# Products of the expert vectors spread over two groups, and a shorter string of dummy matmuls at the turn

**Trace summary.** One profiled execution on the slowest core, in us unless ns is written; L12 is line 12 of the kernel. 1 busy time (PEld: TensorE's weight loads), 2 busy tenths in 40 slices (PEclk: granted clock), 3 DMA queues, 4 the chain that ended last, 5 costly groups with the idle time before them and its releaser, 6 DMA issues.

```text
span 1218.8 us, 29243 instructions
## 1 busy us (share of the span) xinstructions
PE 1191.5 (98%) x11548; PEld 1090.4 (89%) x11548; DVE 696.1 (57%) x1539; ACT 498.6 (41%) x1143; POOL 579.4 (48%) x590
## 2 busy tenths in 40 slices
PE   6899999999999999999999999999999999999997
PEld 2669999999999999999999999999968899989996
DVE  5665566766566666656666665653564945555000
ACT  5644433343443334344433434442214444444443
POOL 5773334333343434324343432322337877777764
PEclk9999999999999999999999999999989999999999
DMA  7451011001111111110111111002016431443110
GB/s 225 113 170 29 24 40 30 30 30 30 36 29 36 30 30 29 30 43 24 34 30 32 27 30 36 8 22 88 31 34 234 140 127 57 156 165 107 45 39 1
DMA packets 48247, 74.76 MB, mean 61 GB/s; under 512 B 7797, under 2 KB 36789, under 8 KB 48116
## 3 DMA queue, kind: packets, MB, share of 16 engines
q1 hardware_dynamic: 41396, 61.82, 15.7%
q0 software_dynamic: 6720, 11.07, 3.0%
HBM read 61.59 MB, written 12.65 MB: 61 GB/s over the span
## 4 chain that ended last, share of the span: by engine, by line
PE 91%; DVE 3%; DMA 2%; ACT 1%; issue 1%; POOL 1%; SPq 1%; POOLq 0%; DVEq 0%
PE ps L1330 27%; PE ps L1345 13%; PE ps L1569 6%; PE ps L1585 6%; PE ps L1195 3%; PE ps L1574 3%; PE ps L1290 3%; PE ps L1589 3%; PE ps L1299 3%; PE ps L1220 3%; PE ps L1212 3%; PE ps L1223 2%; PE ps L1350 2%; PE ps L1599 2%; PE ps L1297 2%; PE ps L1267 2%
## 5 line engine op out<-in xcount | busy, mean ns | idle before, releaser
L440 POOL TENSOR_TENSOR gl<-sg,gh 128x256 fp32r<-128x256 f32 x144 | 108.2, 751 | 392.1 <-ACT gh L994 392.0
L1330 PE MATMUL ps<-xh,wgh 128*128 128x256 f32 x864 | 263.7, 305 | 0.0
L1330 PE MATMUL ps<-xl,wgh 128*128 128x256 f32 x864 | 243.4, 282 | 0.0
L1330 PE MATMUL ps<-xh,wgl 128*128 128x256 f32 x864 | 242.7, 281 | 0.0
L664 DVE TENSOR_TENSOR MP<-ps,mE 128x512 f16<-128x512 f32 x126 | 87.1, 691 | 153.2 <-PE ps L1212 150.3
L1330 PEld LDWEIGHTS ps<-xh,wgh 128*128 128x128 f32 x864 | 163.7, 189 | 7.9 <-issue 7.0
L1330 PEld LDWEIGHTS ps<-xl,wgh 128*128 128x128 f32 x864 | 164.2, 190 | 0.0
L1330 PEld LDWEIGHTS ps<-xh,wgl 128*128 128x128 f32 x864 | 163.6, 189 | 0.0
L990 ACT ACTIVATE sg<-ps 128x256 f32<-128x256 f32 x144 | 55.4, 385 | 262.0 <-PE ps L1330 262.0
L947 ACT CAST Xs<-ps 128x512 f16<-128x512 f32 x126 | 73.6, 584 | 142.1 <-PE ps L1220 142.1
L1345 PE MATMUL ps<-woh,gh 128*128 128x392 f32 x288 | 108.9, 378 | 1.2 <-POOL gl L440 1.2
(11 more groups left out here) (215 smaller groups left out, 2637.2 us busy)
## 6 DMA issues: line engine op xcount, KB each, us to landing
W<-w_dram SPq DMA_DIRECT2D x16, 1536.0 KB, 10.4
betaT<-betaT_dram SPq DMA_DIRECT2D x48, 128.0 KB, 3.0
kin<-kv_dram SPq DMA_DIRECT2D x24, 192.0 KB, 2.6
kqT<-qT_dram SPq DMA_DIRECT2D x48, 96.0 KB, 2.6
vin<-kv_dram SPq DMA_DIRECT2D x24, 192.0 KB, 2.4
x_dram<-x2r SPq DMA_DIRECT2D x24, 192.0 KB, 2.0
woT<-woT_dram SPq DMA_DIRECT2D x1, 2304.0 KB, 9.0
stage<-w_gate_dram SPq DMA_DIRECT2D x6, 384.0 KB, 9.4
```

The costliest lines, as they stand in the source:

```text
L440: pool.tensor_tensor(gl[n % 2][:, :], gp[n % 2][:, :], gh[n % 2][:, :].bitcast(F32), ALU.subtract).then_inc(gl_ok, 1)
L1330: mm = pe.matmul(ps[n % 2][:, kind * TB:(kind + 1) * TB], w[:, kind, a, cs], v[m % 2][:, a, :], start=(a == 0 and x == 0), stop=(a == KT - ...
```

**Timings so far.**

| | before |
|---|---|
| profiled execution | 1220.51 us, span 1218.8 us |
| TensorE matmul busy | 1191.5 us (98%) |
| VectorE, ScalarE, GpSimd busy | 696.1, 498.6, 579.4 us |
| chain that ended last | TensorE 91% |
| TensorE busy in 20 to 40, 40 to 60 us | 19.70, 16.87 us |
| ScalarE busy in 20 to 40, 40 to 60 us | 14.39, 12.05 us |
| GpSimd busy in 20 to 40, 40 to 60 us | 17.35, 13.43 us |
| granted TensorE clock, mean | 0.995 |

**Task.**

```python
for t in range(S):                                   # S = 768, B = 4, H = 8, D = 48
    y[:, :, t] = einsum('bhd,bhde->bhe', q[:, :, t], state)
    v_old = einsum('bhde,bhd->bhe', state, kt)       # kt: normed key
    state = state + bt * einsum('bhd,bhe->bhde', kt, vt - v_old)
x = y as 3072 rows of 384
gate = 1 / (1 + exp(-(x @ w_gate)));  val = x @ w_val    # 384 -> 1536
x = (gate * val) @ w_out                                 # 1536 -> 384
logits = normed(x) @ normed(expert_emb).T / tau          # 8 experts
expert_idx = argmax(logits);  gate_w = softmax(logits)[expert_idx]
out[mask_e] = gate_w * (maximum(x[mask_e] @ w1[e], 0) @ w2[e])   # 384 -> 1024 -> 384
```

**Modification.** In the first group, products 3 to 8 leave the waits of the levels, which get dummies instead. Product 3 stands in the place of the six dummies at the end of the first group, products 4 to 8 and the transposes of the expert vectors stand in the second group. All three chunks now use one PSUM bank, so each chunk waits for ScalarE's copy of the one before. At the turn 20 dummies follow the table instead of 36, and piece 5 of the first expert's weights is split before the last gated product of the last step, instead of after the gates.

```diff
@@ -845,6 +845,8 @@
                 gated(n + 4)
             if settled(s) is not None:
                 gate_c(settled(s))
+            if s == NS - 1:
+                split_piece(5)
             if g is not None:
                 residual(g, 0)
                 residual(g, 1)
@@ -872,7 +874,7 @@
                     x_low(cg)
                 if l == 6:
                     scaled_transposed(s + 1)
-                    if s == 0:
+                    if s == 1:
                         expert_weights()
             residual(s, 0)
             residual(s, 1)
@@ -925,7 +927,7 @@
         gate_c(last)
         gate_d(last)
 
-        for c in range(5, WC // PIECE):
+        for c in range(6, WC // PIECE):
             split_piece(c)
         for e in range(1, E):
             split_expert(e)
@@ -975,7 +977,7 @@
 
         def expert_product(c):
             act.wait_ge(wet_ps, c + 1)
-            nc.scalar.copy(woeT[:, c * 512:(c + 1) * 512], (ps[0], pD, ps[0])[c][0:E, :]).then_inc(wet_ok, 1)
+            nc.scalar.copy(woeT[:, c * 512:(c + 1) * 512], ps[0][0:E, :]).then_inc(wet_ok, 1)
 
         def weight_high(n):
             act.wait_ge(w_in[n % NST], 16 * (n // NST + 1))
@@ -1082,6 +1084,8 @@
             else:
                 expert_transposed()
                 weight_high(0)
+            if s == 1:
+                expert_product(1)
             first_inverse(s, 0)
             if cg is None:
                 expert_product(0)
@@ -1094,11 +1098,11 @@
                     x_high(cg)
                 if l == 5:
                     keys_transposed(s + 1)
-                if cg is None and l in (2, 3):
-                    expert_product(l - 1)
-                elif cg is None:
+                if s == 1 and l == 2:
+                    expert_product(2)
+                if cg is None and l in (1, 4, 5, 6):
                     weight_high(max(1, l - 2))
-                elif l > 2:
+                elif cg is not None and l > 2:
                     weight_high(6 * s + l - 1)
             if cg is None:
                 weight_high(5)
@@ -1361,8 +1365,8 @@
                 pe.wait_ge(en_ok, 1)
                 pe.wait_ge(wot_in, 16)
             if a == 0:
-                wait(pe, wet_ok, c - 1)
-            mm = pe.matmul((ps[0], pD, ps[0])[c][0:E, :], enT[:, a, :], woT[:, a, c * 512:(c + 1) * 512], start=(a == 0), stop=(a == KT - 1))
+                wait(pe, wet_ok, c)
+            mm = pe.matmul(ps[0][0:E, :], enT[:, a, :], woT[:, a, c * 512:(c + 1) * 512], start=(a == 0), stop=(a == KT - 1))
             if a == KT - 1:
                 mm.then_inc(wet_ps, 1)
 
@@ -1480,7 +1484,11 @@
             gram(s, 1)
             if cg is not None:
                 weights_w(cg)
-                warm(4, pC)
+                if s == 1:
+                    expert_product(4)
+                    expert_product(5)
+                else:
+                    warm(4, pC)
             else:
                 expert_transposes()
                 warm(5, pC)
@@ -1489,7 +1497,10 @@
             if cg is not None:
                 outputs_y(cg, 0)
                 outputs_y(cg, 1)
-                warm(6, pC)
+                if s == 1:
+                    expert_product(6)
+                else:
+                    warm(6, pC)
             else:
                 expert_product(1)
                 expert_product(2)
@@ -1497,26 +1508,20 @@
             if cg is not None:
                 outputs_y(cg, 2)
                 outputs_y(cg, 3)
-            else:
-                expert_product(3)
             for l in range(1, LEVELS):
                 half_masked(s, l, 0)
                 half_masked(s, l, 1)
                 if l == 5:
-                    if cg is None:
-                        pe.wait_ge(wet_ok, 2)
                     key_transposes(s + 1)
-                elif cg is None and l < 4:
-                    expert_product(2 * l + 2)
+                elif s == 1 and l < 3:
+                    expert_product(6 + l)
                 else:
                     warm(2, pA)
                 half_products(s, l, 0)
                 half_products(s, l, 1)
-                if cg is None and l < 3:
-                    expert_product(2 * l + 3)
-                elif cg is None and l == 5:
+                if s == 1 and l == 5:
                     expert_weights()
-                elif l == 1:
+                elif l == 1 and cg is not None:
                     state_update(cg)
                 elif l == 3 and cg is not None:
                     y_transposes(cg)
@@ -1530,7 +1535,10 @@
             half_inverse(s, 0)
             warm(1, pA)
             half_inverse(s, 1)
-            warm(6, pA)
+            if s == 0:
+                expert_product(3)
+            else:
+                warm(6, pA)
 
         for s in range(NS):
             if s == LAG:
@@ -1543,7 +1551,7 @@
         wait(pe, gp_ok, NSTEP)
         warm(42)
         pe.wait_ge(tab_ok, 1)
-        warm(36)
+        warm(20)
         wait(pe, pay_ok, NM)
         pe.transpose(ps[4][0:NG, 0:P], gate[:, :, :].rearrange("p b c -> p (b c)"), mI[:, :]).then_inc(gT_ps, 1)
         warm(10)
```

**Effect.** Run time stayed within half a per cent, down by 0.44%.

The changed kernel takes 1213.32 us (median of 6 runs, 1212.47 to 1215.15), the kernel before 1218.09 us (6 runs, 1216.74 to 1220.18): ratio 0.9956, 95% interval 0.9945 to 0.9967, so 4.8 us faster. The prediction was 1213.7 us.

The account below looks back on a forecast made before the run. The prediction took TensorE's in-order stream, in the opening and at the turn between the expert layers, to bound the kernel. Opening -1.5, turn -2.6 and +0.1 gave -4.0 us: 1213.7 us, range 1211.0 to 1216.8.

Parts of the forecast that it names:

- First group: Opening, first group: levels 1 to 3 give back about 1.2 us each, later levels limit this; gain put at 2.5 us.
- holds the later levels: Opening, first group: ScalarE's copies and weight casts hold levels 4 to 6 at about 2 us each.
- the cap: Opening, first group: GpSimd's low parts, ready only a little before the residual, cap the gain at 2.5 us.
- nothing is gained ahead of level 1: Opening, first group: product 3 and level 1 gain nothing, as VectorE works on the next group's norms until the first masks.
- Second group: Opening, second group: two products (1.88 us), one in level 2, replace four dummies and an idle wait; loss of 1.0 us.
- Turn: Between the two expert layers: 16 dummies removed at 0.161 us each, 2.6 us gained; 0.1 us lost in the sum.
- the gates were taken to hold nothing back: At the turn: gate ready at 905.45 us, shortened string ending near 907.0, so the gate delays nothing.
- The moved weight piece: Ahead of the last gated product: 1.5 us of VectorE fits just into the wait; 0 to 0.3 us lost.
- the sum: Whole kernel: opening -1.5, turn -2.6, plus 0.1, together -4.0 us, which every later wait follows.

**Why the prediction was right, term by term.**

The main cause of the gain: TensorE's in-order stream no longer carries four expert products between levels 1 and 3 of the first group, and the string of dummies ahead of the gates is 16 shorter, which one weight piece moved forward lets count. With the new opening alone the lowest run fell from 1216.73 to 1214.48 us (2.25 us), and in traces with like clocks the gated layer starts 2.25 us earlier. The turn is worth 1.88 us between the traces without a half-clock stretch there, 2.05 if the end of the span is taken. Together that is 4.1 to 4.3 us, and the lowest runs of the two kernels, 1216.73 and 1212.47, differ by 4.26. The medians differ by 4.8 us. The other 0.5 us may be half-clock stretches or chance; that is not settled.

- **First group, forecast 2.5 us, measured 2.02.** The mechanism held, the count did not. I charged two products to each of levels 1 to 3, some 1.2 us each. In fact two stood between levels 1 and 2, two between 2 and 3 and none behind, and these two steps gave 1.29 and 0.96 us (2.93 to 1.64, 2.84 to 1.88); the two steps after them grew by 0.20. The half microsecond by which the leaving transposes shortened the step to level 6 went into a wait for ScalarE, which holds the later levels as I had said. GpSimd's low parts were not the cap: the last was done 1.3 us before TensorE used it. That nothing is gained ahead of level 1 held as well: with the new opening TensorE waits there 1.18 us for VectorE's mask, which stands behind its norms. A trace in which TensorE reached the levels 1.55 us later, after a half-speed start, ended its opening only 0.42 us later.
- **Second group, forecast a loss of 1.0 us, measured 0.25.** This is the term that was mis-sized. I charged for two products that replace four dummies, for one in level 2 and for the transposes. VectorE's masks and norms hold this group up to level 1: with the moved products cut to 32 columns level 1 came 10.36 us after the gram products, with full ones 10.37. Only the product in level 2 costs, 0.49 us (2.47 against 1.98, and 1.98 again in the kernel without a product there), and the transposes nothing (from level 3 to the next gram products 10.82 us in both kernels). The other 0.24 us came back ahead of level 1, where VectorE's subtractions and mask met GpSimd's work at other moments and took 2.95 us instead of 3.19. That I had not forecast.
- **Third group, forecast nothing, measured a gain of 0.48 us.** GpSimd's string of weight parts now ends earlier against this group's masks, and VectorE's 128x512 subtraction beside it takes 0.84 us instead of 1.32. It ends 0.54 to 0.55 us behind GpSimd's instruction in either case. A placement that let TensorE come 0.5 us earlier gave that back: the subtraction started earlier, took 1.35 us and ended at the same time. The Trainium skill, GPSIMD Engine Reference, section Specifications, says that GpSimd's interfaces to SBUF are shared with VectorE and contended by VectorE instructions with two SBUF inputs; the traces agree, since this subtraction has two such inputs, and so has the mask after it, which in the second group took 0.93 us instead of 0.42.
- **Turn, forecast 2.6 us less 0.1, measured 1.88 to 2.05.** The dummies were priced correctly at 0.161 us, but the gates were taken to hold nothing back. This is the step of the turn that failed. It came from a string of 78 dummies whose first 5.7 us ran at 1.2 GHz; at 2.4 GHz the shortened string ends sooner and TensorE waits 0.60 us for the gates. With 36 dummies put back into the changed kernel the lowest run rose by 2.04 us, with 12 in place of 20 it did not fall.
- **The moved weight piece, forecast a loss of 0 to 0.3 us and a last piece done in time.** It cost 0.01 us at most where it went. What I had not said is that it is needed: with the piece back behind the gates TensorE waits 0.82 us for it and the lowest run rises by 1.43 us.

So the sum came out 0.8 us small, from an opening worth 0.75 us more, a turn worth some 0.5 us less, and the 0.5 us that the medians add. The forecast started from 1217.78 us, the median of three runs, where six give 1218.09; that is why the time itself is only 0.4 us off. That it came so close is partly luck. In the opening the first group's gain was put 0.5 us too high and the price of the second group's moved products 0.5 us too high, and the two cancel. What is left over, 0.24 and 0.48 us, comes from how VectorE met GpSimd, which the forecast did not hold at all, and it more than makes up for what the turn fell short.

**What to carry to other kernels.**

- Work that fills a wait is free only up to what ends that wait. Read for each slot which engine releases the next instruction: two products between levels of the first group cost 1.29 and 0.96 us, the same products ahead of the second group's first masks cost nothing, since VectorE's norms were due anyway.
- When a string of dummies stands before two results of another engine, cut it and move that engine's work together. Here putting 16 dummies back cost 2.0 us and putting the piece back 1.4 us, though both together had gained only 1.9 to 2.05: whichever one is left undone becomes the bound.
- Before pricing a stretch from one trace, read its granted clock: a term read from dummies at half the clock hides the wait that appears at the full one.

**What the runs showed of the hardware.**

- Executions of one kernel differ by whole microseconds through stretches of some 3 to 7 us at 1.2 GHz. In the fourteen traces they stand in four places: near 16 us in six of them, in the second group in three, in the third in two and at the turn in four. Those in the levels began within 1 us after TensorE had waited 0.98 to 1.25 us: in the third group of the first trace of before (a wait of 1.25 us), in the second group of its second trace (1.24), and twice in the second group with narrow products (0.98 and 0.99). At the turn TensorE waits 1.19 and then 1.63 us; the clock fell 0.5 to 0.8 us into the second wait in three traces and 0.2 us after it in one. The same waits also passed without one, and a wait of 1.91 us at the gates did too, so that the waits are the cause is not shown. The Trainium skill, TensorE: Matmul & The Clock Gate, part 1, says that activity of the recent past sets the gate and that the same kernel differs from run to run at its start; the traces agree, with gram products of the first group at 3.79 us in some and 2.00 in others.
- At the very start the column of the granted clock can't be trusted: it stood at 1.00 where the same 16 gram products took 3.79 us instead of 2.00, and five dummies after them 1.78 us instead of 0.99.
- VectorE's 128x512 fp16 subtraction took 0.69 us alone and up to 2.08 beside a 1.8 us fp32 subtraction of GpSimd, and the mask after it 0.42 us alone and 0.93 beside GpSimd's squares. The pair of masks that read PSUM took 1.27 to 1.29 us with GpSimd's subtraction beside it or without.
